# Attention output of a one-head unit as two matmuls per chunk, each on half of the array's columns

**Profiler page.** The page is one execution under the profiler, slowest core; times in us unless marked ns, Lnnn a source line. Parts: engine busy times, 40 slices in busy tenths (PEclk is TensorE's granted clock), DMA queues, the critical chain, the costliest instruction groups (busy, mean ns, idle before and its releaser), DMA issues.

```text
span 1281.9 us, 23141 instructions
## 1 busy us (share of the span) xinstructions
PE 1203.8 (94%) x6784; PEld 1039.2 (81%) x6784; DVE 896.5 (70%) x1870; ACT 702.2 (55%) x1534; POOL 790.3 (62%) x579
## 2 busy tenths in 40 slices
PE   3678999999998999999999999999999999999997
PEld 2667887888887888888888888788888888888887
DVE  7999999999999999999999995015532222222221
ACT  5667777766776766777766765345432222222221
POOL 4898888888987888988888986332222222222221
PEclk9679999999999999999999999999999999999999
DMA  6410022000022100022000000504001001010000
GB/s 201 168 56 13 20 62 75 30 21 22 23 68 64 32 21 21 25 66 68 28 26 13 21 11 12 188 12 170 1 1 66 1 1 65 0 50 1 1 33 17
DMA packets 46420, 56.81 MB, mean 44 GB/s; under 512 B 13296, under 2 KB 28656, under 8 KB 45808
## 3 DMA queue, kind: packets, MB, share of 16 engines
q1 hardware_dynamic: 46320, 55.59, 13.7%
HBM read 45.61 MB, written 9.96 MB: 43 GB/s over the span
## 4 chain that ended last, share of the span: by engine, by line
PE 71%; issue 12%; DVE 6%; ACT 5%; POOL 4%; DVEq 0%; DMA 0%; ACTq 0%; POOLq 0%; SPq 0%
PE ps L683 15%; PE ps L728 15%; PE ps L611 11%; PE ps L626 10%; PE ps L598 9%; PE ps L579 4%; PE ps L563 2%; PE ps L564 2%; PE ps L653 2%; DVE best L973 1%; POOL keep L1104 1%; DVE work L1005 1%; DVE best L964 1%; PE ps L580 1%; ACT kT_hi_over_lo L755 1%
## 5 line engine op out<-in xcount | busy, mean ns | idle before, releaser
L1104 POOL TENSOR_SCALAR keep<-scores,best 128x576 f32<-128x576 f32 x144 | 253.6, 1761 | 58.3 <-DVE best L964 55.9
L1148 POOL TENSOR_TENSOR elu_lo<-elu_h,elu_hi 128x512 fp32r<-128x512 f32 x72 | 92.9, 1290 | 305.7 <-ACT elu_hi L755 305.7
L598 PEld LDWEIGHTS ps<-v_and_one,weights_T 128*128 128x128 f32 (+1 forms) x1440 | 183.5, 198 | 56.0 <-issue 49.3
L598 PE MATMUL ps<-v_and_one,weights_T 128*128 128x129 f32 (+2 forms) x1440 | 196.1, 285 | 34.9 <-ACT x L865 33.0
L1110 POOL TENSOR_TENSOR kept_weights<-work,keep 128x576 f32<-128x576 f32 x144 | 205.9, 1430 | 26.8 <-POOL keep L1104 17.8
L964 DVE MAX8 best<-work 128x8 f32<-128x576 f32 x288 | 213.8, 742 | 0.2
L1043 DVE TENSOR_SCALAR exp_h<-exp_h 128x512 f32<-128x512 f32 x72 | 30.7, 427 | 239.9 <-ACT exp_h L907 239.9
L755 ACT ACTIVATE weights_T<-ps 128x512 f32<-128x512 f32 (+1 forms) x288 | 115.1, 433 | 118.6 <-PE ps L580 105.1
L907 ACT ACTIVATE exp_h<-ps 128x512 f32<-128x512 f32 x72 | 43.1, 598 | 194.3 <-PE ps L683 194.3
L821 ACT ACTIVATE work<-scores,exp_bias 128x576 f32<-128x576 f32 x144 | 111.6, 775 | 24.4 <-DVE best L964 24.0
L563 PE MATMUL ps<-kT_hi_over_lo,qT_hi 128*128 128x288 f32 (+1 forms) x320 | 106.1, 347 | 20.1 <-DVE kT_hi_over_lo L937 15.5
(11 more groups left out here) (83 smaller groups left out, 2880.7 us busy)
## 6 DMA issues: line engine op xcount, KB each, us to landing
kT_raw<-kT SPq DMA_DIRECT2D x64, 144.0 KB, 2.8
w_in_raw<-w_in SPq DMA_DIRECT2D x8, 1024.0 KB, 7.5
w_out_raw<-w_out SPq DMA_DIRECT2D x8, 1024.0 KB, 5.5
qT_raw<-qT SPq DMA_DIRECT2D x64, 96.0 KB, 2.5
ffn_rows<-act SPq DMA_DIRECT2D x18, 256.0 KB, 2.1
v_and_one<-v SPq DMA_DIRECT2D x16, 256.0 KB, 2.7
rows<-ffn_rows SPq DMA_DIRECT2D x4, 1024.0 KB, 6.5
out<-out_rows SPq DMA_DIRECT2D x16, 256.0 KB, 2.4
```

What stands on the lines that cost most here:

```text
L598: mm = pe.matmul(ps[:, B_OUT, 0:2 * D + 1], pt[0:k, c, :], rhs, start=(c == 0), stop=(c == FULL))
L1104: nc.gpsimd.tensor_scalar(keep[:, :], sc[:, i, :], best[:, i, TOP - 1:TOP], None, ALU.is_ge).then_inc(kept, 1)
```

**Timings so far.**

| what | value |
|---|---|
| time, median of 3 (range) | 1283.04 us (1282.46 to 1285.85) |
| span of the profiled execution | 1281.9 us |
| TensorE matmul busy | 1203.8 us (94%) |
| TensorE weight load busy | 1039.2 us (81%) |
| VectorE busy | 896.5 us (70%) |
| ScalarE busy | 702.2 us (55%) |
| GpSimd busy | 790.3 us (62%) |
| attend matmuls (L598) | 1440 instructions, 196.1 us busy, mean 285 ns |
| attend weight loads (L598) | 1440 instructions, 183.5 us busy, mean 198 ns |

**Task.**

```python
def _attn_ref(q, k, v) -> np.ndarray:
    B, H, S, D = q.shape
    top_k = 32
    scale = 1.0 / np.sqrt(D)
    scores = scale * np.matmul(q, k.transpose(0, 1, 3, 2))
    kth = np.partition(scores, -top_k, axis=-1)[..., -top_k:-top_k + 1]
    mask = scores >= kth
    scores = np.where(mask, scores, -1000000000.0)
    scores = scores - np.max(scores, axis=-1, keepdims=True)
    attn = np.exp(scores)
    attn = attn / (np.sum(attn, axis=-1, keepdims=True) + 1e-09)
    return np.matmul(attn, v).astype(np.float32)

def _moe_ref(x, w_in, w_out) -> np.ndarray:
    h = x @ w_in
    g = h - np.tanh(h)
    return (g @ w_out).astype(np.float32)
...
# _moe2_ref: the same shape of layer with elu(h) in place of h - tanh(h)
...
# attention output -> rows of 512 -> _moe_ref -> _moe2_ref
```

**Change tried.** In units 0 to 7 each chunk's matmul of 128 queries by 129 moving columns (the values of both heads of a pair and a column of ones) becomes two matmuls, of 64 queries each, by 65 moving columns (the one head's values and the ones). The first writes PSUM partitions 0 to 63, the second 64 to 127. Unit 8 keeps its single matmul of 129 columns. The column of ones moves between the two heads' values, so the tile grows from 129 to 130 columns per pair, and each of the value loads is split into one per head, with segments of 64 elements in place of 128.

```diff
-        vals = place("v_and_one", [P, FULL + 1, H // 2, 2 * D + 1])
+        vals = place("v_one_v", [P, FULL + 1, H // 2, 2 * (D + 1)])
...
             def load_v(b, j):
-                sp.dma_start(vals[:, 0:FULL, j, 0:2 * D],
-                             v[b][j, 0:FULL * P, :].rearrange("(c p) d -> p c d", p=P)).then_inc(v_in[j], DMA)
-                sp.dma_start(vals[0:REST, FULL, j, 0:2 * D], v[b][j, FULL * P:S, :]).then_inc(v_in[j], DMA)
+                for e in (0, 1):
+                    to, of = slice(e * (D + 1), e * (D + 1) + D), slice(e * D, e * D + D)
+                    sp.dma_start(vals[:, 0:FULL, j, to], v[b][j, 0:FULL * P, of].rearrange("(c p) d -> p c d", p=P)
+                                 ).then_inc(v_in[j], DMA)
+                    sp.dma_start(vals[0:REST, FULL, j, to], v[b][j, FULL * P:S, of]).then_inc(v_in[j], DMA)
...
                 for c in range(FULL + 1):
                     k = P if c < FULL else REST + 1
                     if v_unit < H:
-                        rhs = vals[0:k, c, v_unit // 2, :]
+                        cols = slice(v_unit % 2 * D, v_unit % 2 * D + D + 1)
+                        rhs = vals[0:k, c, v_unit // 2, cols]
                     else:
-                        rhs = vals[0:k, c, bass.ds(rd.pair_before, 1), :].rearrange("p a n -> p (a n)")
-                    mm = pe.matmul(ps[:, B_OUT, 0:2 * D + 1], pt[0:k, c, :], rhs, start=(c == 0), stop=(c == FULL))
+                        cols = slice(0, 2 * D + 1)
+                        rhs = vals[0:k, c, bass.ds(rd.pair_before, 1), cols].rearrange("p a n -> p (a n)")
+                    if v_unit < H:
+                        for half in (0, D):
+                            mm = pe.matmul(ps[half:half + D, B_OUT, cols], pt[0:k, c, half:half + D], rhs,
+                                           start=(c == 0), stop=(c == FULL))
+                    else:
+                        mm = pe.matmul(ps[:, B_OUT, cols], pt[0:k, c, :], rhs, start=(c == 0), stop=(c == FULL))
                 mm.then_inc(attended, 1)
...
-                            col, to = D * (unit % 2), x[:, unit * D:(unit + 1) * D]
+                            col, to = (D + 1) * (unit % 2), x[:, unit * D:(unit + 1) * D]
...
-                        nc.vector.reciprocal(rinv[:, k:k + 1], ps[:, B_OUT, 2 * D:2 * D + 1]).then_inc(inverted, 1)
+                        nc.vector.reciprocal(rinv[:, k:k + 1], ps[:, B_OUT, D:D + 1]).then_inc(inverted, 1)
```

More of the change, by code:

```diff
@@ L586, in attend @@
                 if v_unit in (0, 2, 4) and u >= 0:
-                    pe.wait_ge(v_in[v_unit // 2], (rd.batch + 1) * 2 * DMA)
+                    pe.wait_ge(v_in[v_unit // 2], (rd.batch + 1) * 4 * DMA)
                     if v_unit == 4:
-                        pe.wait_ge(v_in[3], (rd.batch + 1) * 2 * DMA)
+                        pe.wait_ge(v_in[3], (rd.batch + 1) * 4 * DMA)
                 pe.wait_ge(turned_copied, t + 1)
@@ L868, in round_ @@
                             after(sc_e, x_turned, rd.rho)
-                            nc.scalar.activation(x[:, TAIL_AT:DM], ps[:, B_OUT, 0:2 * D],
-                                                 ACT.Copy, scale=rinv[:, i:i + 1]).then_inc(x_out, 1)
+                            halves = ps[:, B_OUT, 0:2 * (D + 1)].rearrange("p (e n) -> p e n", e=2)
+                            nc.scalar.activation(x[:, TAIL_AT:DM].rearrange("p (e n) -> p e n", e=2),
+                                                 halves[:, :, 0:D], ACT.Copy, scale=rinv[:, i:i + 1]).then_inc(x_out, 1)
                     if u == 4 and rd.old and not (isinstance(rd.rho, int) and rd.rho == LAST_OLD):
@@ L1021, in _ @@
             nc.vector.memset(pt[REST:REST + 1, FULL, :], 1.0).then_inc(ones_set, 1)
-            nc.vector.memset(vals[REST:REST + 1, FULL, :, 0:2 * D], 0.0).then_inc(ones_set, 1)
+            nc.vector.memset(vals[REST:REST + 1, FULL, :, :].rearrange("p j (e n) -> p j e n", e=2)[:, :, :, 0:D], 0.0
+                             ).then_inc(ones_set, 1)
             ve.wait_ge(ones_set, 3)
-            nc.vector.memset(vals[REST:REST + 1, FULL, :, 2 * D:2 * D + 1], EPS).then_inc(ones_set, 1)
+            nc.vector.memset(vals[REST:REST + 1, FULL, :, D:D + 1], EPS).then_inc(ones_set, 1)
             k_low_part(0, 0)
@@ L1135, in _ @@
             nc.gpsimd.memset(ident[:, :], 0.0).then_inc(blank_set, 1)
-            nc.gpsimd.memset(vals[:, :, :, 2 * D:2 * D + 1], 1.0).then_inc(ones_set, 1)
+            nc.gpsimd.memset(vals[:, :, :, D:D + 1], 1.0).then_inc(ones_set, 1)
             po.wait_ge(blank_set, 1)
```

**Estimate beforehand.** VectorE's work was taken as the floor of the steady part, TensorE as the bound from 700 to 795 us. Gains of 3 to 6 us and 3 to 5 us were summed as 1283 less 7, about 1276 us, range 1264 to 1335.

**Outcome.** New time over old: 0.9974, so close to no change.

| | before | after |
|---|---|---|
| time, median (range) | 1283.96 us (1281.99 to 1285.85), 12 runs | 1280.77 us (1279.77 to 1281.82), 12 runs |
| ratio after / before, 95% interval | | 0.9974 (0.9967 to 0.9981) |
| span of the profiled execution | 1281.9 us | 1279.3 us |
| TensorE matmul busy | 1203.8 us | 1173.1 us |
| TensorE weight load busy | 1039.2 us | 974.3 us |

The kernel became 3.2 us faster, 0.26 per cent. TensorE's busy time fell by 30.7 us, so about a tenth of what TensorE gave back reached the end.

A forecast was written before the change was run, and what follows sets the result against it.

The forecast's parts named there:

- Side by side: Attend on TensorE: shorter only if both halves of the array stream together, then 0.6 to 0.8 us, from 1.11 us.
- What an attend gives back: TensorE's attends: 0.3 to 0.5 us less in each of 128 units, 40 to 65 us in all.
- VectorE hides most of it: First stage: VectorE's unchanged work is a floor that hides most of TensorE's 40 to 65 us.
- the end of the stage: From 700 to 795 us, where TensorE binds and VectorE idles 10.1 us: a few attends give 3 to 5 us.
- the steady part: About 600 us, VectorE idle 7.2 us in 400, some 11 us over the part: 3 to 6 us come back.
- the attends' waits for x: TensorE's attends wait 8.5 us for x; some of this comes back, inside the other gains.
- Value loads off the path: Value loads in smaller segments: off the path, as DMA is at a 0.13 share.
- The other side: 64-column loads and matmuls run one behind the other: attend 1.6 us, 0.5 us more, 1322 us; chance of slower 0.36.
- The slack of 25 us: TensorE's idle of 17 us in 400, about 25 us, subtracted from 64 us more over 128 units.

**Why the prediction was right in direction and wrong in size.**

The forecast was 1276 us, 7 us less than before, with a range of 1264 to 1335 us; measured was 1280.77 us, 3.2 us less.

**The main cause.** The kernel became 3.2 us faster (ratio 0.9974) because the attend got shorter on TensorE, and no more than that because VectorE, busy for 392.8 of 400 us, sets the pace of the first stage. TensorE gave back 29 us there (0.23 us in each of 128 units). With VectorE's work reduced by 0.6 us per unit in both kernels, the same change is worth 21.3 us (1274.18 against 1252.9 us). And with three of the five chunks of every attend left out of the kernel before, 96 us off TensorE, it took 1276.98 us, only 7.1 us less.

**Side by side: right.** The prediction said that the attend gets shorter only if the two halves of the array stream together, and then falls from 1.11 us to between 0.6 and 0.8 us; it gave no working for these two numbers. The attend fell to 0.73 us. With the same twenty instructions ordered so that neighbours use the same half, it took 1.13 us and the kernel 1295.15 us.

**What an attend gives back: too large.** The prediction took 0.3 to 0.5 us from each unit, 40 to 65 us in all. The attend itself gave 0.39 us, but the forecast left out what a change of the array's shape costs: 0.15 us per unit, seen in the four transposes behind the attend (0.44 us before, 0.59 us after). The net was 0.23 us, 29 us in all. With four of five chunks whole and only the last one split, the 0.15 us were there in full and the kernel took 1297.28 us, against 1281.9 us with all chunks whole.

**VectorE hides most of it: right, but the rest was counted too high.** This is the step that failed. The prediction counted 3 to 5 us at the end of the stage and 3 to 6 us in the steady part, 7 us in all. Measured in the profiles, the end gave 1.2 us and the part before it 1.4 us.

The end was sized from the 10.1 us that VectorE idles between 700 and 795 us. But 9.6 of them lie behind 783 us, where VectorE has done its last search and only waits for three attends. One of these isn't split, and the other two give 0.23 us each. The remaining 0.8 us is a lag that TensorE no longer has: the first of the three attends starts 1.9 us behind the start of VectorE's last MATCH_REPLACE8 in place of 2.7 us.

The steady part was sized from VectorE's 7.2 us of idle time in 400 us, without a reading of what ended its waits. With three of the five chunks left out 4.8 us were still idle, so TensorE had caused 2.4 us. The change took away 2.5 us outside of a single pause near 408 us, but a new wait for scores behind that pause, where TensorE's granted clock was 0.51 in place of 0.72, took 1.6 us back, so 0.8 us was left. The prediction didn't have the pause. It also expected the attends' waits for x to shrink; from 300 to 700 us they grew from 8.5 to 13.9 us, as TensorE now waits for VectorE. The 7 us of the forecast are what 96 us off TensorE bring, not what 29 us bring.

**Value loads off the path: not contradicted.** With the loads whole again the kernel took 1280.45 us against 1280.77 us, the same within the intervals. The new layout alone, with the old matmuls, was 1.3 us slower than before (1.0004 to 1.0023); why isn't known, and the transfers were not shown to be the reason.

**The other side.** The prediction's way to a slower kernel, 1322 us, was that each pair of a 64-column load and its matmul costs 0.08 us. They cost 0.037 us alternating between the halves and 0.057 us on one half. The slack of 25 us that was assumed for that side was too generous: with the queries split and 129 moving columns, 38 us more on TensorE moved the time by 25 us, so some 13 us were absorbed.

**What to carry to other kernels.**

When two engines are both over 95 per cent busy, relieving one brings only that part of the other's idle time which it caused, and what it shortens behind the other's last work. Read what ended the idle time before counting any of it, and look where in the stretch it lies. Leave out most of the relieved work once (here three of five chunks: 7.1 us) to learn the ceiling before costing the change. Lighten the second engine in both versions to see what the change is worth on its own (here 21.3 us for a visible 3.2). Put short matmuls on alternating parts of the array, not one part after the other, and charge each change of the array's shape (here 0.15 us per unit), at the instruction that follows as well.

**What the hardware showed that was not expected.**

- Ten float32 instructions with 128 weight columns took 1.06 us with 65 moving columns and 1.11 us with 129: halving the moving columns brought almost nothing.
- Twenty instructions with 64 weight columns and 65 moving ones took 0.73 us when neighbours lay on different halves of the array and 1.13 us on the same half. With 129 moving columns and alternating halves they took 1.25 us.
- Four transposes of 128 columns took 0.44 us behind matmuls of the whole array and 0.59 us behind matmuls of half of it.
- At the one pause near 408 us TensorE stood idle for 2.7 us in the kernel before and for 3.8 us in the kernel after. The mean granted clock of 408 to 414 us was 0.72 and 0.51, and only in the second kernel did VectorE then wait for scores (1.6 us).
- GpSimd took 1.41 us for the key subtraction (64x576) that VectorE does in 0.96 us, and moving six of them away from the engine that was 98 per cent busy changed the time by nothing that can be measured (ratio 1.0003).
